# Reordering the first steps of a token mixing: sines, z's remainders, the second angle's limits

## The diff under test

On ScalarE the two sines of block 0 move ahead of the rounding of the last duo. On the DVE the limit of block 1's angle moves behind the remainder of block 0. On GpSimd the last duo's remainder and the sum of x for block 2 move behind block 0's imaginary part of z, and the sum for block 3 behind block 0's remainder. Two waits for the last duo (pv) are added for the buffers that z_f shares.

```diff
--- before.py
+++ after.py
@@ -581,24 +581,30 @@
                 if sl == DUOS:
                     rest_x(sl - LAG_PV - 1)
                     whole_x(0)
-                elif sl > DUOS:
+                elif DUOS < sl < DUOS + LAG_PV:
                     rest_x(sl - LAG_PV - 1)
                 if sl == DUOS + 2:
                     whole_x(1)
 
-            whole_x(2)
             for t in range(B * NS):
                 pool.wait_ge(sines, t + 1)
                 pool.wait_ge(xtok_copied, t + 1)
+                if t == 0:
+                    pool.wait_ge(pv, DUOS)
                 if t >= 2:
                     pool.wait_ge(zlo_i, t - 1)
                 nc.gpsimd.tensor_tensor(z_f[:, t % 2, 1], x_tok[:, t % 2], sin_full[:, t % 2],
                                         ALU.mult).then_inc(zi_made, 1)
-                if t + 3 < B * NS:
+                if t == 0:
+                    whole_x(2)
+                    rest_x(DUOS - 1)
+                elif t + 3 < B * NS:
                     whole_x(t + 3)
                 pool.wait_ge(zhi_done, t + 1)
                 nc.gpsimd.tensor_tensor(z_lo[:, t % ZR, 1], z_f[:, t % 2, 1], z_hi[:, t % ZR, 1].bitcast(F32),
                                         ALU.subtract).then_inc(zlo_i, 1)
+                if t == 0:
+                    whole_x(3)
 
             for i in range(B * NH):
                 nc.gpsimd.iota(token_of[:, i:i + 1], pattern=[[0, 1]], base=i // NH * S + HALF_S - i % NH * P,
@@ -711,6 +717,11 @@
                 act.wait_ge(turns_sem, 2 * t + 1)
                 nc.scalar.activation(turns[:, t % 2], turns[:, t % 2], ACT.Copy, bias=-MAGIC).then_inc(turns_sem, 1)
 
+            def take_sines(t):
+                act.wait_ge(reduced, t + 1)
+                nc.scalar.activation(sin_half[:, t % 2], theta[:, t % 2], ACT.Sin, scale=0.5)
+                nc.scalar.activation(sin_full[:, t % 2], theta[:, t % 2], ACT.Sin).then_inc(sines, 1)
+
             def copy_xtok(t):
                 act.wait_ge(xtok_mm, t + 1)
                 if t >= 2:
@@ -735,6 +746,8 @@
                 if sl == DUOS + 2:
                     act.wait_ge(normed, DUOS)
                     whole_turns(0)
+                if sl - LAG_ROUND_X == DUOS - 1:
+                    take_sines(0)
                 if 0 <= sl - LAG_ROUND_X < DUOS:
                     round_x(sl - LAG_ROUND_X)
                 if sl == DUOS + 2:
@@ -756,9 +769,8 @@
 
             for t in range(B * NS):
                 b, s = t // NS, t % NS
-                act.wait_ge(reduced, t + 1)
-                nc.scalar.activation(sin_half[:, t % 2], theta[:, t % 2], ACT.Sin, scale=0.5)
-                nc.scalar.activation(sin_full[:, t % 2], theta[:, t % 2], ACT.Sin).then_inc(sines, 1)
+                if t:
+                    take_sines(t)
                 if t + 1 < B * NS:
                     whole_turns(t + 1)
                     copy_xtok(t + 1)
@@ -970,6 +982,10 @@
                 dve.wait_ge(reduce_step, 3 * t + 1)
                 nc.vector.scalar_tensor_tensor(out=th, in0=k, scalar=-TWO_PI_LO, in1=th,
                                                op0=ALU.mult, op1=ALU.add).then_inc(reduce_step, 1)
+
+            def limit(t):
+
+                th = theta[:, t % 2]
                 dve.wait_ge(reduce_step, 3 * t + 2)
                 nc.vector.tensor_scalar(th, th, PI_SAFE, -PI_SAFE, ALU.min, ALU.max).then_inc(reduced, 1)
 
@@ -987,6 +1003,7 @@
                 if sl == DUOS + 1:
                     split_lo(dve, first["tok"])
             reduce(0)
+            limit(0)
 
             for t in range(B * NS):
                 b, s = t // NS, t % NS
@@ -997,6 +1014,8 @@
                 nc.vector.scalar_tensor_tensor(out=h, in0=h, scalar=-2.0, in1=h, op0=ALU.mult,
                                                op1=ALU.mult).then_inc(reduce_step, 1)
                 dve.wait_ge(reduce_step, 3 * (t + 1))
+                if t == 0:
+                    dve.wait_ge(pv, DUOS)
                 if t >= 2:
                     dve.wait_ge(zhi_done, t - 1)
                     dve.wait_ge(zlo_r, t - 1)
@@ -1004,9 +1023,13 @@
                                                op0=ALU.add, op1=ALU.mult).then_inc(z_made, 1)
                 if t + 1 < B * NS:
                     reduce(t + 1)
+                    if t:
+                        limit(t + 1)
                 dve.wait_ge(zhi_done, t + 1)
                 nc.vector.tensor_tensor(z_lo[:, t % ZR, 0], z_f[:, t % 2, 0], z_hi[:, t % ZR, 0].bitcast(F32),
                                         ALU.subtract).then_inc(zlo_r, 1)
+                if t == 0:
+                    limit(1)
                 if t + 1 < NS:
                     split_lo(dve, first["tok"] + t + 1)
                 if t == B * NS - 1:
```

## The computation

```python
# attention with 4 sinks and a window of 128; B, H, S, DH = 2, 8, 768, 64; D = 512
a = softmax(where(keep, q @ k.T / sqrt(DH), -1e9));  x = (a @ v) as (B, S, D)
# first mixing
theta = x @ w_theta
zr, zi = x * cos(theta), x * sin(theta)
y = einsum('ts,bsd->btd', w_tok_r, zr) + einsum('ts,bsd->btd', w_tok_i, zi)
u = x + y
x2 = u + maximum(u @ w_ch, 0)
# second mixing, a normalisation and a two-layer network
u2 = x2 + real(fft(fft(x2, axis=1), axis=2))
out = u2 + maximum(norm(u2) @ w_ch1, 0) @ w_ch2
```

## The kernel as it stood

| what | value |
|---|---|
| median of 3 runs | 584.2 us |
| profiled execution, own time | 583.75 us |
| its span in the profile | 582.0 us |
| busy share PE, DVE, ACT, POOL | 97%, 45%, 37%, 41% |
| granted clock of TensorE | 1.00 |
| chain that ended last, share of PE | 86% |

### One profiled run, no edit

The page is one execution under the profiler, slowest core; times in us unless marked ns, Lnnn a source line. Parts: engine busy times, 40 slices in busy tenths (PEclk is TensorE's granted clock), DMA queues, the critical chain, the costliest instruction groups (busy, mean ns, idle before and its releaser), DMA issues.

```text
span 582.0 us, 8919 instructions
## 1 busy us (share of the span) xinstructions
PE 567.1 (97%) x3503; PEld 474.6 (82%) x3503; DVE 264.3 (45%) x552; ACT 215.6 (37%) x521; POOL 237.9 (41%) x253
## 2 busy tenths in 40 slices
PE   6989998999999999999999999999999999999997
PEld 4767777888888888999988888888888888888885
DVE  6999978955565462674555110223101132111112
ACT  5888865634243244232554632311101111111010
POOL 7999997534424241974576645501000002000000
PEclk9999999999999999999999999999999999999999
DMA  8998011221000003210021432201000001000002
GB/s 194 268 243 262 2 56 49 67 84 36 2 2 0 2 24 122 86 41 1 2 74 37 144 109 76 69 0 73 0 1 0 2 1 51 22 0 2 0 1 73
DMA packets 10058, 33.12 MB, mean 57 GB/s; under 512 B 1424, under 2 KB 2064, under 8 KB 10000
## 3 DMA queue, kind: packets, MB, share of 16 engines
q1 hardware_dynamic: 9216, 30.58, 18.4%
q0 software_dynamic: 480, 1.57, 0.7%
q10 hardware_dynamic: 320, 0.39, 0.2%
HBM read 29.39 MB, written 3.15 MB: 56 GB/s over the span
## 4 chain that ended last, share of the span: by engine, by line
PE 86%; DVE 8%; issue 2%; POOL 1%; ACT 1%; DMA 1%; ACTq 0%; DVEq 0%
PE banks L1142 83%; DVE e_sb L921 3%; DVE pt_own L949 1%; DVE pt_prev L950 1%; PE banks L1230 1%; DMA q_in<-qT 1%; PE banks L1321 1%; DVE fold_lo L1030 1%; POOL p_sb L554 0%; POOL e_sb L540 0%; DVE u L1135 0%; PE banks L1381 0%; PE banks L1384 0%; PE banks L1178 0%; ACT e_sb L696 0%
## 5 line engine op out<-in xcount | busy, mean ns | idle before, releaser
L1123 DVE SCALAR_TENSOR_TENSOR h_lo<-banks,h_hi 128x512 fp32r<-128x512 f32 x48 | 33.2, 691 | 195.7 <-ACT h_hi L891 195.7
L891 ACT ACTIVATE h_hi<-banks 128x512 fp32r<-128x512 f32 x48 | 28.6, 596 | 205.1 <-PE banks L1142 201.3
L1142 PE MATMUL banks<-w_hi,h_hi 128*128 128x512 f32 x192 | 75.7, 394 | 0.0
L1142 PE MATMUL banks<-un_hi,w_hi 128*128 128x512 f32 x192 | 75.1, 391 | 0.0
L1142 PE MATMUL banks<-un_lo,w_hi 128*128 128x512 f32 x192 | 75.0, 391 | 0.0
L1142 PE MATMUL banks<-w_lo,h_hi 128*128 128x512 f32 x192 | 74.9, 390 | 0.0
L1142 PE MATMUL banks<-un_hi,w_lo 128*128 128x512 f32 x192 | 74.8, 390 | 0.0
L1142 PE MATMUL banks<-w_hi,h_lo 128*128 128x512 f32 x192 | 74.8, 389 | 0.0
L331 POOL TENSOR_TENSOR w_lo<-stage_mlp,w_hi 128x512 fp32r<-128x512 f32 x32 | 41.1, 1306 | 38.2 <-ACT w_hi L317 38.2
L1142 PE MATMUL banks<-tok_hi,z_hi 128*128 128x512 f32 x192 | 50.3, 343 | 1.8 <-DVE z_lo L1008 1.8
L679 POOL DMA_INDIRECT out<-u,token_of x6 | 6.0, 998 | 110.1 <-DVE u L1135 109.2
(11 more groups left out here) (167 smaller groups left out, 1187.2 us busy)
## 6 DMA issues: line engine op xcount, KB each, us to landing
stage_mlp<-w SPq DMA_DIRECT2D x16, 512.0 KB, 3.5
v_sb<-v SPq DMA_DIRECT2D x8, 576.0 KB, 20.2
stage<-w_tok SPq DMA_DIRECT2D x6, 768.0 KB, 4.3
k_in<-kT SPq DMA_DIRECT2D x14, 198.0 KB, 14.9
q_in<-qT SPq DMA_DIRECT2D x14, 192.0 KB, 15.9
stage<-dft_s SPq DMA_DIRECT2D x3, 768.0 KB, 4.5
out<-u SPq DMA_DIRECT2D x5, 256.0 KB, 2.1
stage<-w_theta SPq DMA_DIRECT2D x2, 512.0 KB, 11.9
```

Of the source, the lines that this page charges most:

```text
L891: nc.scalar.activation(h_hi[:, g % 3], bank[UP_BANK[g % 3]][:], ACT.Relu).then_inc(hhi_done, 1)
L1123: nc.vector.scalar_tensor_tensor(out=h_lo[:, g % 3], in0=bank[UP_BANK[g % 3]][:], scalar=0.0, in1=h_hi[:, g % 3].bitcast(F32), op0=ALU.max ...
L1142: return pe.matmul(o, lhsT, rhs, start=start, stop=stop, skip_group_check=True)
```

## Forecast, written ahead of the run

TensorE's wait for z ahead of the first mixing matmul was taken as the bound; starting at about 95.6 instead of 96.88 gains 1.3 us, so 584.2 - 1.3 = 582.9 us, between 581.6 and 584.6.

## Measured

About level: a run takes 0.29% less time than it did.

The changed kernel took 582.96 us (median of 21 runs, 581.76 to 584.1), the kernel before beside it 584.48 us (median of 21, 583.08 to 585.93). The medians lie 1.5 us apart. The ratio is 0.9971, with a 95% interval of 0.9962 to 0.998, which is 1.7 us gained, between 1.2 and 2.2.

A forecast was written before the change was run, and what follows sets the result against it.

The forecast's parts named there:

- The bound: Ahead of the first mixing matmul: TensorE idles 1.78 us for z; starting at about 95.6 instead of 96.88 gains 1.3 us.
- Sines first: On ScalarE: sines start at about 87.5 and end at about 88.65, bringing the DVE's two products 1.2 us earlier.
- The price on TensorE: Last rounding moves from 88.14 to 88.65, third angle's matmuls from 88.84 to near 89.35; TensorE ready at 95.6.
- the way in which all could be lost: GpSimd's third-turn sum of x, behind its z product, ends late and TensorE waits: 584.6 us; no separate chance given.
- z's remainders: Before mixing: DVE's starts near 93.6, slow beside GpSimd's 1.68 us one from about 93.0, and ends at about 95.2.
- What the forecast credited to the limit: On the DVE: with the second angle's limits (1.39 us) behind it, z's remainder starts near 93.6, after the second reduction.
- z's rounding: Ahead of z's remainders: z_hi starts near 91.95 and ends near 93.0; before the change z was rounded from 93.13.
- To the end: Behind the first mixing matmul TensorE is busy almost without a gap, so the 1.3 us gain should last.

## Review

### Why the prediction was right

**The bound.** The forecast was 582.9 us, a gain of 1.3 us; measured were 582.96 us and a gain of 1.5 us between medians, 1.7 by the ratio (1.2 to 2.2). It said that TensorE waited for z ahead of the first mixing matmul, and that the gain would be this wait less what the change charges TensorE. The traces show that: the wait of 1.78 us is gone, and the stretch from the last duo's last matmul to the first mixing matmul went from 9.18 to 7.86 us, 1.32 us less. This is the main cause of the measured gain; what lies between it and 1.5 or 1.7 us is within the interval and has no cause shown. The kernels with parts of the change put back bear it out: with stretches of 7.85, 8.76, 8.88, 8.88 and 9.06 us they took 0.9973, 0.9986, 0.9989, 0.9989 and 0.9998 of the time of before. So the mechanism was right, and the step of z's chain that ends last, told below, was not.

**Sines first.** With the sines ahead of the last duo's rounding they were to start at about 87.5 and end at about 88.65. They started at 87.48 and ended at 88.63; here and below, times of the changed kernel have 0.51 us taken off, by which attention ended later in its trace, so that they compare with those of before. Right. With the sines alone put back the kernel took 0.9998 of the time of before: the other moves together pay next to nothing without them, since GpSimd's product and the sum behind it then keep TensorE waiting 1.60 us for x.

**The price on TensorE.** The third angle was to start 0.51 us later, with all behind it by as much, and TensorE to be ready at 95.6. The third angle came 0.37 us later, a wait of about 0.2 us for GpSimd's sum of x was added, and TensorE started on the mixing at 95.56. So the price was 0.61 us: before, the first mixing matmul could have followed at 94.95, since the sums' matmuls started 0.24 us apart and the last of them at 94.71. The forecast counted from 95.10, the end of that last matmul, 0.15 us too late, and took a price 0.10 us too small. That the two nearly cancel, and 95.6 came out, is luck. The sum of x, which the forecast named only as the way in which all could be lost, did cost something: with that sum moved into GpSimd's idle time the stretch was 7.61 us.

**z's remainders.** The forecast let the DVE's be the last and end at about 95.2. The DVE's ended at 93.92 and GpSimd's at 95.07. Two terms were wrong. The cosine's first product was carried over with the 1.53 us of before and took 0.69, as it began just ahead of GpSimd's product. GpSimd's remainder was let start near 93.0, but the sum of x and the last duo's remainder, moved ahead of it, held it until 93.33. Neither changed the time, as TensorE was later than either remainder; that the last of them was forecast 0.13 us from where it came is luck, since it was the other engine's.

**What the forecast credited to the limit.** It let the DVE's remainder start at 93.6, ahead of the limit and its 1.39 us. By these times the limit, left in place, would have kept the remainder from ending before TensorE was ready at 95.6. But z's rounding came 0.9 us earlier than forecast (91.09 and not 91.95), with the short product, and with the limit alone put back the kernel took 0.9973 of the time of before and the stretch was 7.85 us: beside the other moves this one bought no time. TensorE's readiness, not z, set the start, with 0.20 us to spare.

**What the forecast left out.** It spoke of GpSimd's new order only as a risk, and without that order most of the gain is lost. With it alone put back 0.42 of the 1.32 us were left, and with only the sines moved 0.30. z_hi rounds both halves of z in one instruction, and with the old order GpSimd's half stood behind a 2.08 us wait for x_t, the last duo's remainder and a sum: in that trace it came at 93.82, when the DVE's half had been there since 90.98. The fourth sum, 1.75 us ahead of GpSimd's remainder, cost 1.02 us of the stretch when it alone was put back. So the sines and GpSimd's order pay together, and either one alone leaves TensorE waiting for GpSimd, with the old order for z's remainder and without the sines for the sum of x: without the sines 0.12 us were gained, although GpSimd's order and the limit had moved.

**To the end.** TensorE being busy from the first mixing matmul on, the gain was to last. In six of the eight traces 485.1 to 485.2 us lie between the first mixing matmul and the end of the span, kernel before included, so it does. In the profiled execution of the changed kernel it was 486.3, for the reason in the last section, and in that with the fourth sum put back 486.1. The changed kernel's 21 runs have their median 1.5 us below that of before, so the typical execution keeps the gain.

### What to carry to other kernels

When one instruction needs the products of two engines, list the programs of both in order up to it: an engine's wait for something else (here GpSimd's for x_t) holds back all that stands behind it, and moving one engine's part alone brings little. Count the gain as the wait that vanishes less what the move charges the waiting engine; here the first mixing matmul could have followed at 94.95 and came at 96.88, so 1.93 us vanished, less 0.61 by which TensorE was ready later. A move can be off the path once the others are made (the limit) and still have been on it before them; a run with it alone put back tells the first, and only a run with it alone made would tell the second.

### What the runs showed of the hardware

The DVE and GpSimd took turns rather than sharing. In the changed kernel's timelines above, the DVE's sin_half started at 89.17, 0.05 us ahead of GpSimd's product, and took 0.69 us. In the kernel before it started at 89.86, when GpSimd's sum of x had run since 89.56; that sum took 1.29 us, to 90.85, and sin_half took 1.53, to 91.39, 0.54 behind it. In the changed kernel GpSimd's product, which started into sin_half, took 1.80 us. The DVE's z_f, started at 89.90, ended at 91.57, 0.55 after GpSimd's product ended at 91.02; its second reduction step ended 0.54 after GpSimd's sum (92.73, 93.27); GpSimd's remainder of x then ended 0.61 later; the DVE's z_lo 0.55 after that. The first reduction step, which reads one operand from PSUM, took 0.67 us in the middle of GpSimd's sum. The Trainium skill says, in "SBUF — State Buffer", section "Who interferes with whom", that a DVE instruction with two SBUF inputs contends with a GpSimd instruction that reads SBUF, and that whichever issues first has the shared ports for its whole length. The trace agrees, with 0.69 us against 1.53 for the same instruction.

Such turns also seem to be what makes single executions differ far behind the change. The DVE's remainder of the second transform's table took 1.86 us in the trace of before:

```profile
239.21 1.86 DVE L337 TENSOR_TENSOR cs_lo<-stage,cs_hi 128x772 fp32r<-128x772 f32 x1
```

and 3.80 us in that of the changed kernel, beside GpSimd's row of sums:

```profile
238.43 3.80 DVE L337 TENSOR_TENSOR cs_lo<-stage,cs_hi 128x772 fp32r<-128x772 f32 x1
...
231.63 9.78 POOL L628 TENSOR_TENSOR x<-x_hi,x_lo 128x384 f32<-128x384 f32 x10
```

The last line holds only those of GpSimd's sums that fall in its view. All twelve took 11.73 us in the changed kernel and ended at 241.41, 0.82 ahead of the DVE's remainder; in the trace of before, where the DVE had its turn among them, they took 12.45. That the DVE was kept waiting by the sums is read from these lengths and not shown by a run.

A tile of the channel mixing came late by it, TensorE waited 0.67 us and went on at 242.75, and 486.3 us passed from the first mixing matmul to the end instead of 485.1. Counted from the first mixing matmul, the changed kernel's matmuls lay 0.03 us behind those of before just ahead of this wait and 0.97 two matmuls later, so 0.94 of the 1.2 us fall there; 0.2 come behind the last matmul. The same 3.80 us stand in the trace with the fourth sum put back (486.1 us) and not in the other six, which have 1.86. How often it happens in unprofiled executions, and what in the programs' timing sets it off, stays open.
